# Where one weight's loads, its split and the table reads stand in a fused attention, MoE and feed-forward kernel

## The chip, the cores and the metric

The kernel runs on one core of one Trainium2 chip. The metric is the device time of one execution in microseconds (us). The core has a matrix engine (TensorE, PE in the profile), three others that compute (VectorE or DVE, ScalarE or ACT, GpSimd or POOL) and SyncE (SP), which only issues transfers. Each works through its own program in order, and they meet at semaphores. A letter q behind an engine's name in a row (DVEq, PEldq) is its sequencer: table reads, branches, waits.

## What is computed

Three stages follow each other. x, the output of one, is the input of the next.

```python
# attention: 4 batches, 8 heads, 576 positions, head size 64
mask_plain = (rel >= 0) & (rel < 32)                      # heads 0 to 3
mask_dil = (rel >= 0) & (rel < 128) & (rel % 4 == 0)      # heads 4 to 7
attn = softmax(where(mask, q @ k.T / 8, -1e9)); x = attn @ v   # x becomes [2304, 512]
# mixture of 8 experts, one for each token
logits = x @ w_gate + modality_bias[modality_id]
e_idx = argmax(logits); gate_w = softmax(logits)[e_idx]
x[mask] = gate_w[mask] * (relu(x[mask] @ w1[e]) @ w2[e])  # w1: [512, 1024], w2: [1024, 512]
# last stage: w_in [512, 2048], w_out [2048, 512]
h = x @ w_in
g = where(h >= 1, h, where(h <= -1, 0, (h + 1) ** 2 / 4))
out = g @ w_out
```

## The kernel before

**Attention.** A batch has four units of two heads (unit u: heads 2u and 2u+1; units 0 and 1 plain, 2 and 3 dilated). TensorE goes through steps of one unit: scores of the unit, transposes of the q and k of the *next* unit (`item`, L755 and L760), transposes of the probabilities and products with v of the unit before (L821, L843), and transposes of finished x. So in the step of unit 3 it needs q and k of unit 0 of the next batch. SP issues the loads of q and k (L405) and of v (L411 to L418) in one fixed order; before it loads a unit again it waits until TensorE has used it up. POOL stores x to DRAM: half of a batch (units 0 and 1, L633 and L635) once it is there, the other half (units 2 and 3, L640) at the batch's end.

**The first weight of the last stage,** w_in, is loaded in four chunks of 1 MB (`load_win`, L427), one in each of batches 1, 2 and 3 ahead of the last v of that batch's prefetch, and the fourth behind all. A float32 product is made of three products of parts, so each weight is split in a high part (rounded) and a low part (the rest). POOL splits w_in (`win_split`, L621 and L623) in 16 parts of 128x512, two instructions each: four parts at the start of batches 1 and 2 and eight at the start of batch 3, each time ahead of the stores of x of that batch.

**Routing.** VectorE works out each token's expert, a list of tokens sorted by expert (`sorted_tok`) and a small table `tbl` (tiles of each expert, first tile, place of an expert among the active ones, and so on). `route_done` tells that the table is complete. Engines read single numbers of it into registers with `value_load`.

**Experts.** Tokens go in tiles of 128 (here 18 in all, of two active experts). POOL gathers a tile's rows of x (`gather_x`, L649), TensorE transposes them (`x_transposed`, L905), ScalarE and VectorE write high and low part (`x_high`, `x_low`), TensorE computes h = relu(x w1) in two halves (`h_part`), transposes it (`h_transposed`, L931) and computes y (`y_part`). w1 and w2 of an expert are loaded by SP and split by ScalarE (`w1_high`, `w2_high`) and VectorE (`w1_low`, L1482; `w2_low`, L1487). The products are L919, L920 and L921 wherever they stand. While a tile is computed, x of the next is transposed (between the last `h_part` and the first `y_part`).

**Order around the change.** On TensorE the five table reads (L977, L978, L965 twice, L968) stand behind `route_done` and ahead of the first tile. VectorE goes over all eight experts, reads the tile count of each (L1516), and skips those with none. POOL's loop for tiles 2 and up waits for the last gather, copies the next column of the sorted list to `who`, waits until x is transposed, gathers.

**Last stage.** Six groups of 384 tokens; x is transposed, split (`y_high`, `y_low`, L1543) and multiplied with w_in and w_out. TensorE's first product waits for the split of all of w_in and for three `y_low`.

Of the kernel before, what the change touches and what calls it, by code (L numbers as in the profile page):

```python
# [27 lines left out]
ALU = mybir.AluOpType  # L28
AX = mybir.AxisListType.X

B, H, S, D = 4, 8, 576, 64
# [28 lines left out]
WIN_PARTS = 4  # L60
XUNITS = 10

P = 128
NT = N // P
# [45 lines left out]
def build(nc, q, k, v, mod, w_gate, mod_bias, w1, w2, w_in, w_out, out):  # L110
# [6 lines left out]
    with ctx:  # L117
# [279 lines left out]
        def _(sp):  # L397
# [39 lines left out]
            for b in range(1, B):  # L437
# [8 lines left out]
                load_win(b - 1)  # L446
                next_v(b, 3)
            load_win(KD - 1)
# [105 lines left out]
        def _(pool):  # L554
# [61 lines left out]
            def win_split(b):  # L616

                pool.wait_ge(win_in[b], 16)
                for i in range(WIN_PARTS):
                    fs = slice(i * (F2 // WIN_PARTS), (i + 1) * (F2 // WIN_PARTS))  # L620
                    nc.gpsimd.tensor_copy(win_h[:, b, fs], win_raw[:, b, fs]).then_inc(win_hi, 1)  # L621
                    pool.wait_ge(win_hi, b * WIN_PARTS + i + 1)
                    nc.gpsimd.tensor_tensor(win_l[:, b, fs], win_raw[:, b, fs], win_h[:, b, fs].bitcast(f32), ALU.subtract).then_inc(win_lo, 1)  # L623

            for b in range(B):
                xb = x_dram[b * S:(b + 1) * S, :]
                if b:
                    win_split(b - 1)
                if b == B - 1:
                    win_split(b)  # L630
# [4 lines left out]
                pool.dma_start(xb[whole:S, 0:DM // 2], xo_p[0:S - whole, PBLK - 1].rearrange("p h d -> p (h d)")).then_inc(xo_st[0], 16)  # L635
                pool.wait_ge(o_ev, HU * (b + 1))
# [17 lines left out]
            gather_x(sorted_tok[:, 2:3])  # L654
            pool.wait_ge(route_done, 1)
            n_tiles = pool.value_load(tbl[0:1, 4 * E:4 * E + 1], min_val=NT - 2, max_val=NT + E - 1)
            with pool.Fori(2, n_tiles) as i:
                number = nc.s_assert_within(i, 2, TB - 1, skip_runtime_bounds_check_because="there are at most TB tiles")
# [51 lines left out]
        def _(pe):  # L710
# [226 lines left out]
            def tile(t, split):  # L937
# [13 lines left out]
                x_transposed(t + 2)  # L951
                pe.wait_ge(ht_lo[0], done)
# [23 lines left out]
            pe.wait_ge(route_done, 1)  # L976
            n_tiles = pe.value_load(tbl[0:1, 4 * E:4 * E + 1], min_val=NT - 2, max_val=NT + E - 1)  # L977
            n_act = pe.value_load(tbl[0:1, 4 * E + 1:4 * E + 2], min_val=1, max_val=E)  # L978
            tiles0, tiles1, first1 = tiles_of(0), tiles_of(1), first_of(1)
            x_transposed(1)  # L980
            tile(0, 0)
# [318 lines left out]
        def _(dve):  # L1300
# [166 lines left out]
            nc.vector.tensor_copy(tbl[:, 6 * E + 3:8 * E + 3].rearrange("p (k a) -> p k a", k=2), by_active)  # L1467
# [47 lines left out]
            with dve.Fori(0, E) as e:  # L1515
                tiles = dve.value_load(tbl[0:1, bass.ds(e, 1)], min_val=0, max_val=NT)  # L1516
                with dve.If(tiles > 0):
                    act = dve.value_load(tbl[0:1, bass.ds(e + 3 * E, 1)], min_val=0, max_val=E - 1)
                    split = dve.snap(act * 4)
                    first = dve.value_load(tbl[0:1, bass.ds(e + E, 1)], min_val=0, max_val=NT + E - 1)  # L1520
                    tile(first, split)
                    with dve.If(tiles > 1):
                        with dve.Fori(1, tiles) as i:
                            tile(first + i, None)
                    for c in range(KD):
                        w1_low(c, split + 4)
# [65 lines left out]
```

## Time and profile before

| | us |
|---|---|
| time, median of 3 runs (lowest, highest) | 845.63 (843.98, 846.73) |
| the profiled execution, its own time | 848.18 |
| its span, first to last instruction | 846.1 |
| attention and routing, up to the first tile's first product | 158.5 |
| expert stage, to the first product of the last stage | 231.6 |
| last stage | 456.0 |

The profiled execution took 2.1 us around its span and lies 2.6 us above the median. A row of a view reads: start, duration, engine, line, operation, output<-inputs, shapes, and in square brackets how long the engine had stood idle and what released it. The chain of waits is the sequence of work that ended last, followed back from the end; there, "issue" is time in which nothing that the profile shows was waited for.

### The profile page before, as it was taken

The numbers are of one execution on the slowest core, as the hardware profiler recorded it, in microseconds if no ns is written. First come the engines' busy times: TensorE is split into PE (matmuls) and PEld (weight loads), VectorE is DVE, ScalarE is ACT, GpSimd is POOL, SyncE is SP. The second block draws the span as 40 slices with busy tenths as digits, with TensorE's granted clock in tenths as the row PEclk, the third lists the DMA queues.
The fourth block names the chain that finished last, engine by engine and source line by source line (L and its number), as shares of the span: only waits on it lengthen the run. The fifth ranks groups of instructions, "written<-read, shape, count | busy, mean of one in ns | idle before, by whom it ended". The sixth has DMA issues, their size and how long they took to land.

```text
span 846.1 us, 15554 instructions
## 1 busy us (share of the span) xinstructions
PE 791.7 (94%) x6042; PEld 682.1 (81%) x6043; DVE 360.1 (43%) x697; ACT 320.4 (38%) x623; POOL 115.6 (14%) x171
## 2 busy tenths in 40 slices
PE   5989993599999999998999999999999999999994
PEld 4868872488888888787988888888888888899993
DVE  3866857622212223425543434333443434353431
ACT  3656541422222224325543433333443334344331
POOL 2063371101101110141000200110011010101001
PEclk9999985699999999999999999999999999999998
DMA  9899934792222214912222422344343233101001
GB/s 175 186 225 237 231 94 119 272 151 37 41 46 50 32 43 110 207 44 63 100 101 104 174 103 100 141 162 138 130 163 127 100 127 114 41 1 38 1 0 38
DMA packets 89918, 92.36 MB, mean 109 GB/s; under 512 B 57776, under 2 KB 63688, under 8 KB 89352
## 3 DMA queue, kind: packets, MB, share of 16 engines
q1 hardware_dynamic: 79048, 71.91, 30.4%
q0 software_dynamic: 5344, 14.69, 8.4%
q10 hardware_dynamic: 5472, 4.99, 1.8%
q8 instruction: 39, 0.64, 0.3%
q14 instruction: 15, 0.12, 0.0%
HBM read 76.61 MB, written 14.96 MB: 108 GB/s over the span
## 4 chain that ended last, share of the span: by engine, by line
PE 89%; DVE 3%; issue 2%; ACT 1%; DMA 1%; DVEq 1%; POOL 0%; SPq 0%; ACTq 0%
PE bank L919 23%; PE bank L921 23%; PE bank L920 23%; PE bank L843 3%; PE bank L821 3%; PE bank L1018 2%; PE bank L1000 2%; PE bank L931 2%; PE bank L805 2%; PE bank L760 1%; PE bank L755 1%; PE bank L905 1%; DMA kn<-in_k 1%; PE bank L1030 1%; PE bank L774 1%
## 5 line engine op out<-in xcount | busy, mean ns | idle before, releaser
L1265 ACT ACTIVATE above<-bank,minus 128x384 f32<-128x384 f32 x96 | 55.8, 582 | 177.8 <-DVE ramp L1550 177.8
L1558 DVE TENSOR_TENSOR ramp<-ramp,above 128x384 f32<-128x384 f32 x96 | 53.6, 558 | 103.5 <-ACT ramp L1266 103.5
L1492 DVE TENSOR_TENSOR hT_l<-bank,hT_h 128x512 fp32r<-128x512 f32 x36 | 24.9, 691 | 141.9 <-ACT hT_h L1181 141.9
L1562 DVE TENSOR_TENSOR g_l<-ramp,g_h 128x384 fp32r<-128x384 f32 x96 | 53.6, 559 | 73.0 <-ACT g_h L1286 73.0
L1550 DVE TENSOR_SCALAR ramp<-bank 128x384 f32<-128x384 f32 x96 | 53.4, 556 | 66.8 <-PE bank L921 66.8
L1286 ACT ACTIVATE g_h<-ramp 128x384 fp32r<-128x384 f32 x96 | 50.4, 525 | 72.4 <-DVE ramp L1558 42.0
L919 PE MATMUL bank<-yT_a,win_h 128*128 128x384 f32 x192 | 65.3, 340 | 2.6 <-DVE yT_a L1543 2.6
L921 PE MATMUL bank<-yT_a,win_l 128*128 128x384 f32 x192 | 65.5, 341 | 0.0
L920 PE MATMUL bank<-yT_a,win_h 128*128 128x384 f32 x192 | 65.2, 340 | 0.0
L921 PE MATMUL bank<-yT_b,win_l 128*128 128x384 f32 x192 | 64.8, 338 | 0.0
L919 PE MATMUL bank<-yT_b,win_h 128*128 128x384 f32 x192 | 64.7, 337 | 0.0
L920 PE MATMUL bank<-yT_b,win_h 128*128 128x384 f32 x192 | 64.5, 336 | 0.0
L699 POOL DMA_INDIRECT out_tokens<-o_sb,tok_g x18 | 17.7, 982 | 320.9 <-ACT o_sb L1293 317.2
L919 PE MATMUL bank<-w_h,hT_h 128*128 128x512 f32 x144 | 59.6, 414 | 1.3 <-DVE hT_l L1492 1.3
L919 PE MATMUL bank<-w_h,xT_h 128*128 128x512 f32 x144 | 58.8, 408 | 1.4 <-DVE xT_l L1378 1.4
L1266 ACT ACTIVATE ramp<-ramp,half 128x384 f32<-128x384 f32 x96 | 58.2, 606 | 0.0
L919 PE MATMUL bank<-wo_h,g_h 128*128 128x512 f32 x144 | 58.0, 403 | 0.0
L919 PE MATMUL bank<-w_h,g_h 128*128 128x512 f32 x144 | 57.4, 399 | 0.0
L921 PE MATMUL bank<-w_h,xT_l 128*128 128x512 f32 x144 | 57.1, 396 | 0.0
L921 PE MATMUL bank<-w_h,g_l 128*128 128x512 f32 x144 | 57.0, 396 | 0.0
L920 PE MATMUL bank<-w_l,xT_h 128*128 128x512 f32 x144 | 56.9, 395 | 0.0
L920 PE MATMUL bank<-w_l,g_h 128*128 128x512 f32 x144 | 56.8, 394 | 0.0
(236 smaller groups left out, 1623.0 us busy)
## 6 DMA issues: line engine op xcount, KB each, us to landing
sw<-in_moe_w SPq DMA_DIRECT2D x64, 512.0 KB, 5.4
raw<-in_moe_w SPq DMA_DIRECT2D x16, 512.0 KB, 6.3
y_sorted<-y_sb ACTq DMA_DIRECT2D x19, 256.0 KB, 2.5
qn<-in_q SPq DMA_DIRECT2D x32, 144.0 KB, 3.5
kn<-in_k SPq DMA_DIRECT2D x32, 144.0 KB, 3.8
yraw<-y_sorted SPq DMA_DIRECT2D x6, 768.0 KB, 6.6
win_raw<-in_moe_w_in SPq DMA_DIRECT2D x4, 1024.0 KB, 7.5
vn<-in_v SPq DMA_DIRECT2D x32, 80.0 KB, 4.2
```

Of the source, the lines that this page charges most:

```text
L821: last = pe.transpose(bank[bk][0:nk, i * P:i * P + rows], pr[0:rows, j * nk:(j + 1) * nk], ident[0:rows, 0:rows])
L843: last = pe.matmul(bank[4 + h][PQ * g:PQ * g + PQ, j * (D + 1):(j + 1) * (D + 1)], PT[h][0:nk, c0:c0 + PQ], vt, start=True, stop=True)
L919: pe.matmul(dst, ah, bh, start=start, stop=False)
L920: pe.matmul(dst, ah, bl, start=False, stop=False)
L921: return pe.matmul(dst, al, bh, start=False, stop=stop)
L1265: nc.scalar.activation(above[f % 2], u_bank[f % 3][:, 0:TG], ACT.Relu, bias=minus1).then_inc(r_done, 1)
L1266: nc.scalar.activation(ramp[f % 2], ramp[f % 2], ACT.Square, bias=half, scale=0.5).then_inc(sq_done, 1)
L1286: nc.scalar.activation(g_h[f % 2], ramp[f % 2], ACT.Copy).then_inc(gh_done, 1)
L1492: nc.vector.tensor_tensor(hT_l[:, cs, :].rearrange("p c t -> p (c t)"), bank[3 + half_][:, :], hT_h[:, cs, :].rearrange("p c t -> p (c t)" ...
L1550: nc.vector.tensor_scalar(ramp[f % 2], u_bank[f % 3][:, 0:TG], -1.0, 1.0, ALU.max, ALU.min).then_inc(c_done, 1)
L1558: nc.vector.tensor_tensor(ramp[f % 2], ramp[f % 2], above[f % 2], ALU.add).then_inc(g_done, 1)
L1562: nc.vector.tensor_tensor(g_l[f % 2], ramp[f % 2], g_h[f % 2].bitcast(f32), ALU.subtract).then_inc(gl_done, 1)
```

## The change

1. SP: all four chunks of w_in are loaded behind the last load of q, k and v, that is in batch 3.
2. POOL: no splits in batches 1 and 2. In batch 3, parts 0 to 3 stand ahead of the first store of x and parts 4 to 7 behind it, ahead of the second store. Parts 8 to 15 stand in the expert stage, one behind each gather of tiles 2 to 9. These eight gathers are written out: they read the list's column directly, without the copy and without the wait for the gather before. The loop takes the tiles from 10 on.
3. TensorE: the five table reads stand inside the first tile, behind the transposes of the next x and ahead of the first `y_part`. The first transposes and `h_part` no longer stand behind `route_done`.
4. VectorE: the loop goes over the active experts only (two table reads for each in place of three, and none for an empty one); the number of active experts is read once ahead of it. One write of the table is waited for (L1467).

```diff
@@ SP
-                load_win(b - 1)
                 next_v(b, 3)
-            load_win(KD - 1)
+            for c in range(KD):
+                load_win(c)
@@ POOL
+            def win_split(n):
+                b, i = n // WIN_PARTS, n % WIN_PARTS
+                if i == 0:
+                    pool.wait_ge(win_in[b], 16)
+                fs = slice(i * (F2 // WIN_PARTS), (i + 1) * (F2 // WIN_PARTS))
+                nc.gpsimd.tensor_copy(win_h[:, b, fs], win_raw[:, b, fs]).then_inc(win_hi, 1)
+                pool.wait_ge(win_hi, n + 1)
+                nc.gpsimd.tensor_tensor(win_l[:, b, fs], win_raw[:, b, fs], win_h[:, b, fs].bitcast(f32), ALU.subtract).then_inc(win_lo, 1)
             for b in range(B):
-                if b:
-                    win_split(b - 1)
                 if b == B - 1:
-                    win_split(b)
+                    for n in range(WIN_PARTS):
+                        win_split(n)
                 pool.wait_ge(o_ev, HU * b + 4)
...
+                if b == B - 1:
+                    for n in range(WIN_PARTS, WIN_EARLY):
+                        win_split(n)
                 pool.wait_ge(o_ev, HU * (b + 1))
...
             gather_x(sorted_tok[:, 2:3])
+            loop_from = 2 + KD * WIN_PARTS - WIN_EARLY
+            assert loop_from <= NT - 2
+            for number in range(2, loop_from):
+                pool.wait_ge(xtr_done, number + 1)
+                gather_x(sorted_tok[:, number + 1:number + 2])
+                pool.sem_inc(who_in, 1)
+                win_split(WIN_EARLY + number - 2)
             pool.wait_ge(route_done, 1)
-            with pool.Fori(2, n_tiles) as i:
+            with pool.Fori(loop_from, n_tiles) as i:
@@ TensorE
-            def tile(t, split):
+            def tile(t, split, between=lambda: None):
...
                 x_transposed(t + 2)
+                between()
                 pe.wait_ge(ht_lo[0], done)
...
+            def load_table():
+                pe.wait_ge(route_done, 1)
+                table["n_tiles"] = pe.value_load(tbl[0:1, 4 * E:4 * E + 1], min_val=NT - 2, max_val=NT + E - 1)
+                table["n_act"] = pe.value_load(tbl[0:1, 4 * E + 1:4 * E + 2], min_val=1, max_val=E)
+                table["tiles0"], table["tiles1"], table["first1"] = tiles_of(0), tiles_of(1), first_of(1)
             x_transposed(1)
-            tile(0, 0)
+            tile(0, 0, load_table)
@@ VectorE
-            nc.vector.tensor_copy(tbl[:, 6 * E + 3:8 * E + 3].rearrange("p (k a) -> p k a", k=2), by_active)
+            then(nc.vector.tensor_copy(tbl[:, 6 * E + 3:8 * E + 3].rearrange("p (k a) -> p k a", k=2), by_active))
...
-            with dve.Fori(0, E) as e:
-                tiles = dve.value_load(tbl[0:1, bass.ds(e, 1)], min_val=0, max_val=NT)
-                with dve.If(tiles > 0):
-                    act = dve.value_load(tbl[0:1, bass.ds(e + 3 * E, 1)], min_val=0, max_val=E - 1)
+            active = dve.value_load(tbl[0:1, 4 * E + 1:4 * E + 2], min_val=1, max_val=E)
+            with dve.Fori(0, active) as a:
+                tiles = dve.value_load(tbl[0:1, bass.ds(a + (6 * E + 3), 1)], min_val=0, max_val=NT)
+                first = dve.value_load(tbl[0:1, bass.ds(a + (7 * E + 3), 1)], min_val=0, max_val=NT + E - 1)
```

How the order moves, in three places. On SP, the end of batch 1's prefetch and the start of batch 2's. vn_76 is v of unit 3, qn_65 and kn_69 are q and k of unit 0. Before:

```order
L418 DMA vn_75<-in_v 80x4x64 x2
L427 DMA win_raw<-in_moe_w_in 128x2048
L416 DMA vn_76<-in_v 48x4x64
L418 DMA vn_76<-in_v 80x4x64 x2
L416 DMA vn_76<-in_v 48x4x64
L418 DMA vn_76<-in_v 80x4x64 x2
L405 DMA qn_65<-in_q 96x6x64 x2
L405 DMA kn_69<-in_k 96x6x64 x2
```

The same place after the change:

```order
L419 DMA vn_75<-in_v 80x4x64 x2
L417 DMA vn_76<-in_v 48x4x64
L419 DMA vn_76<-in_v 80x4x64 x2
L417 DMA vn_76<-in_v 48x4x64
L419 DMA vn_76<-in_v 80x4x64 x2
L406 DMA qn_65<-in_q 96x6x64 x2
L406 DMA kn_69<-in_k 96x6x64 x2
```

The transfer of 1 MB no longer stands ahead of v of unit 3 and of q and k of the next batch; a row `L428 DMA win_raw<-in_moe_w_in 128x2048 x4` stands behind the last v of all.

On TensorE, from the last transpose of the routing to the first tile. Before:

```order
L915 MATMUL bank<-ident,gate 24x96
L977 TENSOR_LOAD tbl
L977 ISA x2
L978 TENSOR_LOAD tbl
...
L968 TENSOR_LOAD tbl
L968 ISA x2
L905 MATMUL bank<-ident,xt 128x128 x4
L919 MATMUL bank<-w_h,xT_h 128x512
```

After, the start of the tile and its middle:

```order
L926 MATMUL bank<-ident,gate 24x96
L916 MATMUL bank<-ident,xt 128x128 x4
L930 MATMUL bank<-w_h,xT_h 128x512
...
L916 MATMUL bank<-ident,xt 128x128 x4
L992 TENSOR_LOAD tbl
...
L980 TENSOR_LOAD tbl
L980 ISA x2
L930 MATMUL bank<-w_h,hT_h 128x512
```

The five reads moved from ahead of the first transposes of x to between the second ones and the first product with hT_h (y).

On VectorE, the head of the loop over experts. Before:

```order
L1515 UNCONDITIONAL_BRANCH
L1515 ISA
L1516 TENSOR_LOAD tbl
L1516 ISA x2
L1517 COMPARE_AND_BRANCH
L1518 ISA
L1518 TENSOR_LOAD tbl
L1518 ISA x2
L1520 ISA
L1520 TENSOR_LOAD tbl
```

After:

```order
L1532 TENSOR_LOAD tbl
L1532 ISA x2
L1533 UNCONDITIONAL_BRANCH
L1533 ISA
L1534 TENSOR_LOAD tbl
L1534 ISA x2
L1535 ISA
L1535 TENSOR_LOAD tbl
```

The read and the branch that an empty expert takes part in (L1516, L1517) are gone from the loop; one read stands ahead of it.

## Rows read from the trace of the kernel before

**Rows 1.** The page, clock granted to TensorE in 40 slices of 21.2 us, in tenths.
```profile
PEclk9999985699999999999999999999999999999998
```

**Rows 2.** A wait of TensorE: engine, line, releaser, us in total, times, longest.
```profile
PE bank L919 <- DVE yT_a L1543: 2.6, 1, 2.6
```

**Rows 3.** Timeline of SP in attention: start, us, engine, line, issue.
```profile
47.02 0.61 SPq L427 DMA_DIRECT2D win_raw<-in_moe_w_in  x1
...
48.30 2.56 SPq L418 DMA_DIRECT2D vn<-in_v  x2
...
96.95 1.26 SPq L418 DMA_DIRECT2D vn<-in_v  x2
```

**Rows 4.** Chain of waits in batch 2: start, us, what; L805 begins each step.
```profile
85.84 0.83 PE bank L805 x48
...
92.51 0.82 PE bank L805 x36
```

**Rows 5.** Timeline of TensorE, 54 to 67 us.
```profile
54.91 1.00 PE L805 MATMUL bank<-KT,QT 64*64 64x80 f32 x48
59.21 0.71 PE L755 MATMUL bank<-ident,qn 96*128 96x96 f32 x6 [3.30 <-DMA kn<-in_k]
...
66.03 1.01 PE L805 MATMUL bank<-KT,QT 64*64 64x96 f32 x36
```

**Rows 6.** Timeline of all engines around the first tile, 149 to 172 us.
```profile
152.49 3.49 DVE L1482 TENSOR_TENSOR w_l<-raw,w_h 128x1024 fp32r<-128x1024 f32 x3
...
157.78 0.69 DVE L1378 TENSOR_TENSOR xT_l<-bank,xT_h 128x512 fp32r<-128x512 f32 x1 [1.80 <-ACT xT_h L1169]
...
166.98 0.50 PE L919 MATMUL bank<-w_h,hT_h 128*128 128x512 f32 x1
...
171.12 0.50 PE L919 MATMUL bank<-w_h,hT_h 128*128 128x512 f32 x1 [0.29 <-DVE hT_l L1492]
```

**Rows 7.** Chain of waits ahead of the first transposes of x.
```profile
153.28 2.72 issue
```

**Rows 8.** The first table read on TensorE's sequencer (count, ns, start): its line's instructions.
```profile
L977 PEldq TENSOR_LOAD <-tbl x1: 484/484/484, 152.5 to 152.5; - x1
```

**Rows 9.** TensorE's sequencer at line 953, and TensorE at work in the third tile.
```profile
L953 PEldq EVENT_SEMAPHORE  x2: 51/51/51, 177.7 to 190.0; - x2
...
192.51 0.48 PE L919 MATMUL bank<-w_h,hT_h 128*128 128x512 f32 x1
```

**Rows 10.** POOL: the subtraction of a split (min, median, max ns), gathers alone and beside VectorE.
```profile
L623 POOL TENSOR_TENSOR win_l<-win_raw,win_h x16: 1261/1268/1276, 54.7 to 124.5; 128x512 fp32r<-128x512 f32 x16
...
328.56 0.97 POOL L649 DMA_INDIRECT xt<-x_tokens,who  x1 [7.06 <-PE bank L905]
...
340.65 1.22 DVE L1487 TENSOR_TENSOR w_l<-raw,w_h 128x1024 fp32r<-128x1024 f32 x1
...
340.84 1.88 POOL L649 DMA_INDIRECT xt<-x_tokens,who  x1 [6.77 <-PE bank L905]
```

**Rows 11.** Timeline at the second active expert: ScalarE's and VectorE's first split of w2.
```profile
336.96 1.05 ACT L1177 ACTIVATE w_h<-raw 128x1024 fp32r<-128x1024 f32 x1
...
338.90 1.23 DVE L1487 TENSOR_TENSOR w_l<-raw,w_h 128x1024 fp32r<-128x1024 f32 x1 [3.74 <-ACT w_h L1177]
```

**Rows 12.** Timeline at the end of the expert stage.
```profile
386.22 1.57 ACT L1247 ACTIVATE yT_a<-bank 128x512 fp32r<-128x512 f32 x3 [0.91 <-PE bank L1030]
...
388.08 1.89 DVE L1543 TENSOR_TENSOR yT_a<-bank,yT_a 128x512 fp32r<-128x512 f32 x3 [1.94 <-ACT yT_a L1247]
```

**Rows 13.** Chain of waits there: VectorE's last table read, products at both clocks.
```profile
387.11 0.30 DVEq L1516
...
391.05 0.17 PE bank L920
...
392.54 0.32 PE bank L920
```

**Rows 14.** SP's wait for the table, behind its wait for the last store of x.
```profile
SPq L453 <- DVE tbl L1426: 5.8, 1, 5.8
```

More of the change, by code:

```diff
@@ L60 @@
 WIN_PARTS = 4
+WIN_EARLY = 2 * WIN_PARTS
 XUNITS = 10
@@ L614, in bias_by_token @@
                 nc.gpsimd.tensor_tensor(bias_of, bias_of, bias_0, ALU.add).then_inc(bias_done, 1)
[L616 to L623, printed above, removed]
+            def win_split(n):
[6 more added lines that the diff above has]
+                nc.gpsimd.tensor_tensor(win_l[:, b, fs], win_raw[:, b, fs], win_h[:, b, fs].bitcast(f32), ALU.subtract).then_inc(win_lo, 1)
             for b in range(B):
                 xb = x_dram[b * S:(b + 1) * S, :]
-                if b:
-                    win_split(b - 1)
                 if b == B - 1:
-                    win_split(b)
+                    for n in range(WIN_PARTS):
+                        win_split(n)
                 pool.wait_ge(o_ev, HU * b + 4)
@@ L654, in _ @@
             gather_x(sorted_tok[:, 2:3])
+            loop_from = 2 + KD * WIN_PARTS - WIN_EARLY
[5 more added lines that the diff above has]
+                win_split(WIN_EARLY + number - 2)
             pool.wait_ge(route_done, 1)
             n_tiles = pool.value_load(tbl[0:1, 4 * E:4 * E + 1], min_val=NT - 2, max_val=NT + E - 1)
-            with pool.Fori(2, n_tiles) as i:
-                number = nc.s_assert_within(i, 2, TB - 1, skip_runtime_bounds_check_because="there are at most TB tiles")
+            with pool.Fori(loop_from, n_tiles) as i:
+                number = nc.s_assert_within(i, loop_from, TB - 1, skip_runtime_bounds_check_because="there are at most TB tiles")
                 pool.wait_ge(x_in, number * 16)
@@ L974, in more_tiles @@
                         tile(first + i, None)
[L976 to L979, printed above, removed]
+            table = {}
+            def load_table():
[3 more added lines that the diff above has]
+                table["tiles0"], table["tiles1"], table["first1"] = tiles_of(0), tiles_of(1), first_of(1)
             x_transposed(1)
-            tile(0, 0)
+            tile(0, 0, load_table)
+            n_tiles, n_act, tiles0, tiles1, first1 = (table[k] for k in ("n_tiles", "n_act", "tiles0", "tiles1", "first1"))
             more_tiles(0, tiles0)
@@ L1514, in _ @@
             w1_low(KD - 1, 0)
-            with dve.Fori(0, E) as e:
-                tiles = dve.value_load(tbl[0:1, bass.ds(e, 1)], min_val=0, max_val=NT)
-                with dve.If(tiles > 0):
-                    act = dve.value_load(tbl[0:1, bass.ds(e + 3 * E, 1)], min_val=0, max_val=E - 1)
[L1519 to L1526, printed above, removed]
+            active = dve.value_load(tbl[0:1, 4 * E + 1:4 * E + 2], min_val=1, max_val=E)
+            with dve.Fori(0, active) as a:
+                tiles = dve.value_load(tbl[0:1, bass.ds(a + (6 * E + 3), 1)], min_val=0, max_val=NT)
+                first = dve.value_load(tbl[0:1, bass.ds(a + (7 * E + 3), 1)], min_val=0, max_val=NT + E - 1)
+                split = dve.snap(a * 4)
+                tile(first, split)
+                with dve.If(tiles > 1):
+                    with dve.Fori(1, tiles) as i:
+                        tile(first + i, None)
+                for c in range(KD):
+                    w1_low(c, split + 4)
             def wo_low(c):
```

## The prediction

> **What bounds the kernel now.** TensorE does. Its clock row on the page [rows 1] shows where it is not at full rate: slices 6 to 8 (106 to 169 us: attention's last step, the routing and the first expert tile). Shorter losses do not show in slices of 21 us. So I read the page for where TensorE is cold or idle, then its list of waits for who ends them, and then the chain of waits at each such place. In the expert and last stages its products follow each other without a gap, so work moved off other engines there is worth nothing. There are four places where time is lost, and the change touches each.
>
> (a) In batch 1's step of unit 3 TensorE stands 3.30 us for kn, the k of batch 2's first unit [rows 5]. This step lasts 66.03 - 54.91 = 11.12 us; the same step one batch later lasts 92.51 - 85.84 = 6.67 us [rows 4, 5]. The excess of 4.45 us is the wait plus work at half clock behind it. Ahead of this kn in SP's order stands a transfer of 1 MB of w_in [rows 3].
>
> (b) The gather of the first x has landed at 153.28, but TensorE transposes it only 2.72 us later [rows 7]: it is reading the table, from 152.5 on [rows 8], so until 156.0, 3.4 us for five reads.
>
> (c) At the second active expert VectorE starts the first low part of w2 at 338.90, though ScalarE had its high part at 336.96 + 1.05 = 338.01 [rows 11]. In the 0.89 us between, VectorE's sequencer reads its table.
>
> (d) At the end of the expert stage TensorE stands 2.6 us for the last of the three y_low [rows 2]. VectorE starts them at 388.08, though ScalarE's first copy was there at about 386.8 (three copies from 386.22 in 1.57 us); its last table read, for an empty expert, began at 387.11 [rows 12, 13]. Behind this wait TensorE's products take 0.32 us each in place of 0.17 for a while [rows 13].
>
> **The change part by part.**
>
> *SP: w_in behind all other loads.* The transfer's own issue, 0.61 us and 0.05 to the next, goes from ahead of kn: 0.66 us. The two issues of v right behind it took 2.56 us where such a pair takes 1.26 [rows 3], because the queue was full: 1.30 us more. Those 1.96 us are what SP alone gives. The bytes go too, 1 MB in front of kn on the same transfer engines, so its landing can move by more than its issue, up to the whole wait of 3.30 us. I take 2.6, between 1.96 and 3.30. Below, if the transfers and not the issues had set the pace in another way, only the 0.66 us is sure. Then the clock. Of the excess of 4.45, 1.15 us is not wait but slower work; with a wait of 0.7 us in place of 3.30 I expect the clock to stay up, as it does through the steps of slices 4 and 5 [rows 1], so 1.0 comes back (ends: 0 and 1.15). Term: **3.6 us, between 0.66 and 4.45**. It stays: from here to the routing TensorE has no other wait for a load. The other chunks stood ahead of loads that TensorE did not wait for, so they give nothing.
>
> What is late next? All four chunks are now issued at about 100 to 105 us, behind the last v. POOL needs chunk 0 for batch 3's first parts, and its two stores of x stand behind these. SP waits for both stores before it loads the first w1; before the change the last store has landed 5.8 us before the table is there [rows 14], so there are 5.8 us of slack. Batch 3 has eight parts as before, and one of the two stores now stands in their middle instead of behind them. It costs nothing; with the slack used up, each further us of delay costs one.
>
> *TensorE: table reads.* Without them the transposes start at about 153.4 instead of 156.0. VectorE's part, x_low, cannot follow all the way: it stands behind three w1_low that end at 152.49 + 3.49 = 155.98, so it moves from 157.78 to about 156.1 [rows 6], 1.7 us. The awaited write of the table adds 0.1. So the first tile starts 1.6 us sooner. The reads then cost what they do not hide in the tile. TensorE's sequencer runs ahead of its array: in the third tile it stood behind the transposes of the next x, where the reads now are, at 190.0, and the first product of y ran at 192.51 [rows 9], a lead of 2.5 us. Reads of 3.4 us put the first product of y back by 0.9. Of these, the 0.29 us that TensorE waits for VectorE in the middle of y anyway [rows 6] are absorbed: 0.6. Term: 1.6 - 0.6 = **1.0 us**. Ends: 1.6 if all is hidden; 1.6 - 3.4 + 0.3 = -1.5 if the sequencer had no lead at all, which [rows 9] speaks against.
>
> *POOL: parts in the expert stage.* The gather of tile 2 is issued right after the transposes in tile 0, and its split part runs beside VectorE's third w2_low, which is on the path to the second half of y. The one overlap of this kind in the trace: a w2_low begun at 340.65 keeps its usual 1.22 us, and the POOL gather that begins inside it takes 1.88 us, where one alone takes 0.97 [rows 10]. So POOL pays, and I put VectorE's cost at nothing; the bound is the whole subtraction, 1.27 us [rows 10], so the first tile's term can be -0.3. In the other seven tiles nothing waits for POOL before the next tile's gather, and VectorE splits no weight.
>
> The Trainium skill speaks against this place: SBUF — State Buffer, section "Who interferes with whom", says that a VectorE instruction with two inputs in SBUF and a GpSimd instruction that reads SBUF exclude each other, and that the one issued first makes the other wait to its end. By it the subtraction, if it starts some 0.3 us ahead of the third w2_low, holds it for up to 1 us, and the first tile's term would be 0 instead of 1.0. The rows have only the order in which VectorE came first.
>
> *VectorE: active experts only.* At the second expert the sequencer no longer reads two empty ones and the third number: the first w2_low can start with its input, at 338.05: 0.85 us. The later steps of that tile hang on VectorE one behind the other, so it reaches TensorE. Term: **0.85** (0.5 to 0.9). At the end, y_low 1 can start at 386.8, and the third must wait for ScalarE's third copy at 386.22 + 1.57 = 387.79, so it ends at about 388.45 instead of 388.08 + 1.89 = 389.97: **1.5 us** (1.3 to 1.6). TensorE's wait falls from 2.6 to 1.1 us. The half clock that follows it cost about ten products at 0.15 us, 1.6 us in all, before they are fast again [rows 13]. I take it as gone: **1.6** (0 to 1.6).
>
> Sum: 3.6 + 1.0 + 0.85 + 1.5 + 1.6 = 8.55 us: the span goes from 846.1 to 837.5, the profiled execution's own 848.18 to 839.6. That execution's own time is 2.55 us above the median of the runs. The waits named are in the program's order and not in that execution alone, so from the median it is 845.63 - 8.55 = 837.1 us.
>
> **The rivals.**
>
> *The clock falls all the same.* Both clock terms rest on waits of about 1 us not lowering it. For it: the page's clock is already below full in slice 6 [rows 1], 106 to 127 us, where TensorE's list shows no long wait. Against it: it stays full in slices 4 and 5, where each step also waits for the other engines a little. Then 1.0 + 1.6 are missing: 839.7.
>
> *The load of kn comes hardly sooner.* SP issues without a gap all through attention; if its many small transfers set the pace and not their bytes, 1 MB costs hardly more than its one issue. Then 3.6 becomes 0.66 and the time is 840.0. Against it: the 2.56 us right behind the 1 MB.
>
> *The reads and the lock bite in the first tile.* The sequencer's lead there is shorter and w2_low is held: the term of 1.0 becomes -1.0, and the time 839.1.
>
> *The gains are eaten later* (within 0.3%): two of the three above together, 842 to 844.
>
> *Slower: the in-order POOL queue.* The second store of batch 3 stands behind parts 4 to 7, and these behind the landing of chunk 1, which is now issued together with the three others instead of a batch earlier. SP's first w1 load waits for that store, and the first tile for w1. It decides once the store lands over 5.8 us [rows 14] later than now. To outweigh 8.55 and end 2.9 us above 845.63 it must be 17 us late: 848.5. Against it: behind the last v nothing but stores of x shares the transfer engines with the four chunks.
>
> **How the numbers follow.** The forecast, all terms within their nearer halves: 0.45, 837.1. The clock: 0.18. The kn rival: 0.13. The first tile: 0.10. Two together: 0.10. Slower: 0.04. A measurement of this kernel can tell about 0.3%, 2.5 us, from no change. Faster by more: 0.86; within: 0.10; slower: 0.04. Low end of the range: all terms at their upper ends, 4.45 + 1.6 + 0.9 + 1.6 + 1.6 = 10.15 give 835.5, and 1.5 for the spread of the runs: 834.0. High end: the single rivals and half of the pairs, 842.
>
> **What would show it.** In the profile after: TensorE's wait for kn near 59 us under 1.3 us, and the step of unit 3 in batch 1 near 7 us; the first product of the first tile 1.6 us closer to the landing of the first gather; the first w2_low of the second expert starting within 0.1 us of its input; y_low ending within 0.8 us of ScalarE's third copy, TensorE's wait there near 1.1 us and products of 0.17 us behind it. Wrong would be: a w2_low over 1.3 us in the first tile, SP waiting for a store of x behind the table, or a new dent in the clock row.

## The result and the profile after

| | us, median (lowest to highest) | ratio, 95% interval |
|---|---|---|
| before, 4 executions | 846.18 (843.98 to 848.88) | |
| after, 4 executions | 837.76 (835.83 to 838.85) | 0.9896, 0.9875 to 0.9916 |

The profiled execution of the changed kernel took 838.85 us, its span 837.1 (before: 846.1). By stage the 9.0 us are: 7.2 up to the first product of the first expert tile (158.52 to 151.31), 1.0 in the expert stage, 0.8 in the last stage. Lines of the code moved by 11 behind SP's and POOL's part: L805 is L816, L755 is L766, L919 is L930.

TensorE's timeline at batch 1's step of unit 3 (start us, us, engine, line, operation, out<-in, count, idle before and its releaser), as [rows 5]:

```profile
54.24 1.00 PE L816 MATMUL bank<-KT,QT 64*64 64x80 f32 x48
57.80 1.22 PE L766 MATMUL bank<-ident,qn 96*128 96x96 f32 x6 [2.56 <-DMA kn<-in_k]
58.81 1.49 PE L832 MATMUL bank<-ident,probs 128*80 128x128 f32 x6
...
65.01 1.01 PE L816 MATMUL bank<-KT,QT 64*64 64x96 f32 x36
```

SP's timeline ahead of it, as [rows 3]:

```profile
43.86 2.73 SPq L419 DMA_DIRECT2D vn<-in_v  x2
...
47.29 2.11 SPq L419 DMA_DIRECT2D vn<-in_v  x2
...
52.98 1.05 SPq L406 DMA_DIRECT2D kn<-in_k  x2
```

The wait is 2.56 us in place of 3.30, and the step 10.77 in place of 11.12. Pairs of v still take over 2 us with no w_in among them: such a pair is no sign of the 1 MB. kn is issued 1.2 us sooner, where the prediction had 1.96 for the issue.

Where did the rest come from? The same view by stretches (from:to, length, TensorE busy, granted clock, DMA share, GB/s), first of after:

```profile
118.00:130.00 12.00, 8.21 (x115) 0.97 0.36 99
130.00:140.00 10.00, 0.55 (x2) 0.50 0.18 58
...
150.00:160.00 10.00, 8.69 (x30) 0.67 1.17 345
```

and of before:

```profile
118.00:130.00 12.00, 11.62 (x120) 0.66 0.20 61
130.00:140.00 10.00, 3.08 (x17) 0.50 0.21 49
...
150.00:160.00 10.00, 2.59 (x8) 0.50 0.66 235
```

In before the clock fell to half (1.2 of 2.4 GHz) at 121.8 us, 14 us ahead of the rank products of the routing (L900, now L911); in after at 129.2, 1.3 us ahead of them. TensorE's timeline has them, first of before, then of after:

```profile
135.94 0.40 PE L900 MATMUL bank<-oneh,tri 96*96 96x192 bf16 x1 [2.90 <-DVE oneh L1408]
```

```profile
130.49 0.39 PE L911 MATMUL bank<-oneh,tri 96*96 96x192 bf16 x1 [2.90 <-DVE oneh L1425]
```

Batch 3 began 1.0 us sooner. Its last step began only 0.65 us sooner (111.49 against 112.14): the step of its first unit had taken 0.55 us longer, which is not explained. The rank products came 5.45 us sooner, so 4.8 us are this fall of the clock. I had no term for it. Nothing that the change touches lies in that stretch on TensorE.

The first tile, TensorE's timeline:

```profile
147.75 1.12 PE L916 MATMUL bank<-ident,xt 128*128 128x128 f32 x4 [3.58 <-DMA xt<-x_tokens,sorted_tok]
151.31 0.79 PE L930 MATMUL bank<-w_h,xT_h 128*128 128x512 f32 x1 [2.44 <-DVE xT_l L1395]
```

The transposes now wait for the gather and for nothing else. The first gather's issue on POOL and the tile's first product in before, and the gather in after:

```profile
149.89 1.06 POOL L649 DMA_INDIRECT xt<-x_tokens,sorted_tok  x1 [19.22 <-DVE sorted_tok L1457]
...
158.52 0.80 PE L919 MATMUL bank<-w_h,xT_h 128*128 128x512 f32 x1 [1.41 <-DVE xT_l L1378]
```

```profile
144.44 1.06 POOL L653 DMA_INDIRECT xt<-x_tokens,sorted_tok  x1 [16.20 <-DVE sorted_tok L1474]
```

From the gather to the first product it is 6.87 us in place of 8.63. The second tile's first product, before and after:

```profile
173.97 0.39 PE L919 MATMUL bank<-w_h,xT_h 128*128 128x512 f32 x1
```

```profile
167.72 0.40 PE L930 MATMUL bank<-w_h,xT_h 128*128 128x512 f32 x1
```

From the gather to there it is 23.28 us in place of 24.08. POOL and VectorE in the first tile:

```profile
160.66 1.56 POOL L653 DMA_INDIRECT xt<-x_tokens,sorted_tok  x1 [10.29 <-PE bank L916]
162.24 0.62 POOL L623 CAST win_h<-win_raw 128x512 fp32r<-128x512 f32 x1
162.94 2.15 POOL L625 TENSOR_TENSOR win_l<-win_raw,win_h 128x512 fp32r<-128x512 f32 x1
```

```profile
160.18 1.23 DVE L1504 TENSOR_TENSOR w_l<-raw,w_h 128x1024 fp32r<-128x1024 f32 x1
...
162.52 1.43 DVE L1504 TENSOR_TENSOR w_l<-raw,w_h 128x1024 fp32r<-128x1024 f32 x1
163.87 0.68 DVE L1509 TENSOR_TENSOR hT_l<-bank,hT_h 128x512 fp32r<-128x512 f32 x1
164.78 1.40 DVE L1504 TENSOR_TENSOR w_l<-raw,w_h 128x1024 fp32r<-128x1024 f32 x1 [0.23 <-ACT w_h L1194]
```

The subtraction takes 2.15 us where it took 1.27 [rows 10]; two w2_low take 1.43 and 1.40 where they take 1.23 otherwise.

The second expert, ScalarE and then VectorE, as [rows 11]:

```profile
330.76 1.05 ACT L1194 ACTIVATE w_h<-raw 128x1024 fp32r<-128x1024 f32 x1
```

```profile
331.84 1.23 DVE L1504 TENSOR_TENSOR w_l<-raw,w_h 128x1024 fp32r<-128x1024 f32 x1 [2.88 <-ACT w_h L1194]
```

Its first w2_low starts 0.03 us behind its input (331.81). The end of the expert stage, all engines, as [rows 12]:

```profile
379.24 1.57 ACT L1264 ACTIVATE yT_a<-bank 128x512 fp32r<-128x512 f32 x3 [0.91 <-PE bank L1047]
...
379.87 1.89 DVE L1559 TENSOR_TENSOR yT_a<-bank,yT_a 128x512 fp32r<-128x512 f32 x3 [0.72 <-ACT yT_a L1264]
...
381.90 0.41 PE L930 MATMUL bank<-yT_a,win_h 128*128 128x384 f32 x1 [1.39 <-DVE yT_a L1559]
...
382.15 0.33 PE L931 MATMUL bank<-yT_a,win_h 128*128 128x384 f32 x1
382.32 0.34 PE L932 MATMUL bank<-yT_a,win_l 128*128 128x384 f32 x1
```

The wait fell from 2.62 to 1.39 us, and the products behind it follow each other by 0.17. SP's waits, as [rows 14]:

```profile
SPq L453 <- DMA x_tokens<-xo_d: 24.8, 1, 24.8
...
SPq L454 <- DVE tbl L1443: 2.8, 1, 2.8
```

Of the 5.8 us of slack for the store of x 2.8 are left; it still binds nothing.

### The profile page after: what moved, and what is told of

It reads as the page before. It is cut to its first block, busy times and chain, and to the rows that moved or that the text cites. A ratio compares the mean times of both kernels' runs of the same rounds, so it can differ in the third digit from the quotient of the medians.

```text
span 837.1 us, 15457 instructions
## 1 busy us (share of the span) xinstructions
PE 784.9 (94%) x6042; PEld 674.8 (81%) x6043; DVE 360.8 (43%) x697; ACT 320.1 (38%) x623; POOL 117.2 (14%) x163
## 4 chain that ended last, share of the span: by engine, by line
PE 85%; DVE 5%; ACT 3%; issue 2%; SPq 2%; DMA 1%; ACTq 0%; POOL 0%; DVEq 0%
PE bank L930 23%; PE bank L932 23%; PE bank L931 22%; PE bank L854 2%; PE bank L832 2%; PE bank L1035 2%; PE bank L1017 2%; PE bank L942 2%; DMA kn<-in_k 1%; PE bank L766 1%; PE bank L816 1%; SPq L419 1%; PE bank L1047 1%; PE bank L771 1%; PE bank L916 1%
## 5 line engine op out<-in xcount | busy, mean ns | idle before, releaser
L930 PE MATMUL bank<-yT_a,win_h 128*128 128x384 f32 x192 | 64.7, 337 | 1.4 <-DVE yT_a L1559 1.4
L930 PE MATMUL bank<-yT_b,win_h 128*128 128x384 f32 x192 | 64.6, 337 | 0.0
L930 PE MATMUL bank<-w_h,xT_h 128*128 128x512 f32 x144 | 58.9, 409 | 2.4 <-DVE xT_l L1395 2.4
L930 PE MATMUL bank<-w_h,hT_h 128*128 128x512 f32 x144 | 59.7, 415 | 1.0 <-issue 0.7
L930 PE MATMUL bank<-wo_h,g_h 128*128 128x512 f32 x144 | 58.0, 403 | 0.0
L930 PE MATMUL bank<-w_h,g_h 128*128 128x512 f32 x144 | 57.6, 400 | 0.2 <-DVE g_l L1578 0.2
```

The source lines that it names most:

```text
L930: pe.matmul(dst, ah, bh, start=start, stop=False)
```

## The experiments

Each verdict is against executions of the kernel before on the same chip. Their medians, 846.8 to 847.9 us, span single executions from 843 to 856, wider than the four of the first measurement; so below the trace says where a change acts, and the ratio (with its 95% interval) how much it is worth on average. Ratios of two variants are compared by these intervals as well.

### Each part alone, and the loads put back

SP and POOL alone is the diff's first four pieces, the table its next three, VectorE's loop its last two. The fourth kernel is the changed one with

```diff
+                load_win(b - 1)
                 next_v(b, 3)
-            for c in range(KD):
-                load_win(c)
+            load_win(KD - 1)
```

> The kernel before with only the order of SP's loads and POOL's split parts changed. Theory A (this part caused both what attention gained: 1.0 us at the start of batch 2, and the half clock that begins at 129.2 instead of 121.8 us, 4.4 us): 4.5 to 5 us faster than before, less up to 1 us for POOL's part in the first tile, so 840.5 to 841.5 us; the half clock begins near 129 us. Rival B (where the clock falls in attention's tail has nothing to do with the change, it differs between executions): 0 to 1 us faster, and half clock from 122 or 129 by chance, the same chance as in the two runs below. The wait for kn near 59 us stays above 2 us by both.

Measured: 845.60 us, ratio 0.9975 (0.9946 to 1.0003), which alone is not clear of no change. The half clock began at 120.8 us, and the mean granted clock of its executions, 0.971, is that of the kernel before. TensorE did not wait for kn at all, which neither theory had: its step of unit 3 began at 58.94 us, 4 us later than in before.

> The kernel before with only TensorE's table reads moved into the first tile. Theory A: attention as before, half clock from 121.8 us on; from the issue of the first gather to the first product 6.9 us in place of 8.6; of these 1.7 us the first tile gives back about 0.2, since POOL's subtraction isn't there to hold a w2_low: 1.5 us faster, 844.1. Rival B: the clock's fall near 122 us differs from run to run, and this profile can show 129. Rival C (the reads cost what they give): within 0.5 us of before.

Measured: 847.20 us, ratio 0.9979 (0.9955 to 1.0003). Not clear of no change either. From the first gather's issue to the first product it is 6.74 us, to the second tile's first product 23.07; in before 8.63 and 24.08.

> The kernel before with only VectorE's loop over active experts. Theory A: 0.8 us at the second expert and 1.2 us at y_low, and 0 to 1.6 us of clock behind it: 2.0 to 3.6 us faster, 842 to 843.6; wait for yT_a near 1.4 us, products of 0.17 us behind it; attention as before with the half clock from 121.8 us on. Rival B as above. Rival D (the clock behind yT_a rises and falls on its own): wait 1.4 us and products of 0.32 us behind it all the same, 2.0 us faster.

Measured: 845.81 us, ratio 0.9964 (0.9931 to 0.9996). Its profiled execution took 852.75 us, some 7 of them more than the others' in the expert stage. TensorE's timeline behind the expert stage, first of SP and POOL alone:

```profile
391.12 0.66 PE L930 MATMUL bank<-yT_a,win_h 128*128 128x384 f32 x1 [2.63 <-DVE yT_a L1554]
391.57 0.52 PE L931 MATMUL bank<-yT_a,win_h 128*128 128x384 f32 x1
391.89 0.52 PE L932 MATMUL bank<-yT_a,win_l 128*128 128x384 f32 x1
```

and of VectorE's loop alone:

```profile
395.58 0.41 PE L919 MATMUL bank<-yT_a,win_h 128*128 128x384 f32 x1 [1.39 <-DVE yT_a L1542]
395.83 0.34 PE L920 MATMUL bank<-yT_a,win_h 128*128 128x384 f32 x1
396.01 0.34 PE L921 MATMUL bank<-yT_a,win_l 128*128 128x384 f32 x1
```

The wait of 1.39 us leaves the clock up, that of 2.6 does not. This holds in every profile here: the five without the loop over active experts show a dip to half clock there, the nine with it none. Rival D is out. The last stage itself, from this first product to the end, takes 455.1 to 455.2 us in the nine and 456.0 to 456.7 in the five: the dip costs 0.8 to 1.6 us.

> The changed kernel with the four loads of w_in back at their old places among SP's loads (POOL's parts stay where the change put them). If the loads' place is what helped attention: about 5.4 us slower than the changed kernel, 843, batch 2's first step from 66.0 us and the half clock from 121.8 us. If the place of POOL's parts is what helped: 0 to 1 us slower than the changed kernel, 838 to 839, half clock from 129 us. If neither (rival B): 838, and the clock falls at either time.

Measured: 843.22 us, ratio 0.9953 (0.9929 to 0.9978). kn was waited for 3.43 us in batch 1 and another 1.76 in batch 2, batch 3 began at 94.44 us, and yet the half clock began only at 129.0. With the old order of loads it fell late, with the new order alone early (120.8): rival B stands, and theory A of the fall is refuted. The time is as the loads' place would have it: the changed kernel's mean ratio, below, is 0.9918, 3.0 us less, with 2.5 either way.

The product of the three parts' ratios is 0.9918, 7.0 us; their intervals together leave about 4 us either way.

### The changed kernel again

> The changed kernel once more, unaltered. Of its three parts alone the chip gave 2.0, 1.8 and 1.6 us (ratios 0.9975, 0.9979 and 0.9964, which multiply to 0.992), the first measurement of all together 0.9896. Theory P (the parts add up, the rest was the execution's own clock): ratio 0.990 to 0.993, granted clock spread between 0.966 and 0.978 as for the kernel before, and the half clock can begin at 121 us too. Theory Q (together they keep the clock up in attention's tail): ratio 0.988 to 0.990, and the clock 0.975 or more in nearly every execution.

Measured: 843.46 us, ratio 0.9941 (0.9914 to 0.9969). The half clock began at 127.6 us. Its profiled execution (848.89 us) spent 8.6 us more between the second tile and the last stage than the third measurement's, with waits for a gather and for ScalarE; no figure of that stretch is taken from it. The profile of VectorE's loop alone has such a stretch too, 3.4 us of it one wait for a gather: executions differ by more than the clock.

> The changed kernel a third time, unaltered. Theory P (the parts add up and the first measurement's 8.4 us held some 3 us of the executions' own clock): ratio 0.992 to 0.995. Theory Q (the first measurement was the kernel's own): ratio 0.988 to 0.991. In its profile TensorE waits 1.4 us for yT_a and its products behind it take 0.17 us each by both; batch 2 starts at 61.7 to 65.6 us.

Measured: 838.91 us, ratio 0.9886 (0.9857 to 0.9916). By the ratio alone this is theory Q. But its profile shows what Q excludes, a clock of 0.971 and the early fall:

```profile
118.00:130.00 12.00, 11.39 (x120) 0.65 0.16 52
130.00:140.00 10.00, 3.63 (x19) 0.50 0.26 60
```

The three measurements, weighted by their 4, 12 and 6 executions, give 0.9918, the last two alone 0.9923; the product of the parts was 0.9918. So it fits that the parts add up, within those 4 us, and the change is worth about 7 us on average; the three gave 8.4, 3.3 and 9.0 by their medians (5.0 by the ratio in the second). What decides whether the clock falls near 122 or near 129 stays open. The change is not needed for the late fall and does not ensure it: the changed kernel does both, and of two variants of the kernel before (below, kn ahead) one fell late, at 125.2 us and 5 us ahead of its rank products, while the other dipped for 3.4 us at 122.8 and fell for good at 129.6. Whether the change makes the late fall more frequent was not measured; its part in attention, alone, left the mean clock where it was (0.971).

### What makes kn late

The changed kernel, and the kernel before, with q and k of batch 2's first unit ahead of the last loads of v (in the kernel before also ahead of w_in):

```diff
             for b in range(1, B):
-                next_qk(b, 0)
+                if b != 2:
+                    next_qk(b, 0)
...
+                if b == 1:
+                    next_qk(2, 0)
                 next_v(b, 3)
```

> The changed kernel with the four loads of q and k for batch 2's first unit ahead of the last six loads of v of batch 1 in SP's order. Theory (kn is late because SP issues one transfer behind the other without a gap, some 0.6 us each, and bytes have little to do with it): kn is issued about 3.7 us sooner, at 49.3 us, lands before TensorE asks, the step of unit 3 in batch 1 takes 6.7 us in place of 10.8, batch 2 starts near 61 us: 3 to 4 us faster than the changed kernel. Rival (the transfers set the pace, all batch 2's loads are late and the wait comes back at the next unit): batch 2's second step waits as long, 0 to 1 us faster.

Measured: 836.88 us, ratio 0.9901 (0.9864 to 0.9937), six executions; the changed kernel on the same chip had 0.9941, so it is 3.4 us faster by the ratios, 6.6 by the medians, with intervals that overlap. No wait for kn; TensorE:

```profile
55.03 1.00 PE L819 MATMUL bank<-KT,QT 64*64 64x80 f32 x48
...
61.73 1.01 PE L819 MATMUL bank<-KT,QT 64*64 64x96 f32 x36
```

> The kernel before with nothing changed but the four loads of q and k for batch 2's first unit, ahead of the first load of w_in and of the last six loads of v of batch 1. Theory (SP's queue of issues makes kn late and takes in whatever the start of the execution had lost or won): the step of unit 3 in batch 1 takes 6.7 us in place of 11.1 in every execution; batch 2 starts near 61.7, 63.8 or 65.6 us, as TensorE's clock first rose at 13, 20 or 29 us, instead of 66.0 to 66.8 always: 0.4 to 4.3 us faster than before, 2 us in the median, with a wider spread. Rival (the 1 MB of w_in, now ahead of v only, and the transfers make the next unit's loads late): the wait comes back in batch 2, no gain.

Measured: 844.97 us, ratio 0.9974 (0.9950 to 0.9998). Batch 2 began at 62.09, as the theory has it, but then:

```profile
81.74 1.00 PE L808 MATMUL bank<-KT,QT 64*64 64x80 f32 x48
85.60 1.22 PE L758 MATMUL bank<-ident,qn 96*128 96x96 f32 x6 [2.86 <-DMA kn<-in_k]
...
93.74 0.99 PE L808 MATMUL bank<-KT,QT 64*64 64x96 f32 x36
```

The wait came back one batch later, clock and all: 12.0 us for the step. By the ratio 2.2 us were gained nevertheless. The last kernel makes room in both batches (`if b == 1: next_qk(b, 0)` at the head, `if b + 1 < B: next_qk(b + 1, 0)` ahead of the load of w_in).

> The kernel before with q and k of the next batch's first unit ahead of the load of w_in and of the last six loads of v in batch 1 and in batch 2 as well (with batch 1 alone the wait for kn came back one batch later, 2.9 us at 85.6 us, the step there 12.0 us). Theory (what TensorE waits for is a place in SP's queue, which runs without a gap, and a place that is found in both batches suffices): both steps of unit 3 take 6.7 us, batch 3 starts 26.3 us behind batch 2's start, near 88 to 92 us as the first rise of the clock has it; 2 to 4 us faster than before. Rival (the queue is so far behind that the wait comes back in batch 2 or 3 at another unit, since the two loads of w_in take 1.7 us each of the queue's time): batch 3 starts at 92 us as before, within 2 us of before.

Measured: 845.21 us, ratio 0.9974 (0.9950 to 0.9998). Both steps of unit 3 took 6.7 us (54.73 to 61.42, 82.51 to 89.18), but waits moved to unit 2 of batches 2 and 3, 1.40 and 1.10 us:

```profile
69.77 0.69 PE L763 MATMUL bank<-ident,qn 72*128 72x72 f32 x8 [1.40 <-DMA kn<-in_k]
```

The theory held for the steps and for batch 3's start (89.18), the rival for the waits that came back; the time, 2.2 us less by the ratio, lies where the two meet. Together these starts (us, from TensorE's and SP's timelines) tell how the stage works:

| kernel | batch 0, unit 2 | kn issued | wait for kn | batch 2 | batch 3 |
|---|---|---|---|---|---|
| before | 23.07 | 54.16 | 3.30 | 66.03 | 92.34 |
| table alone | 23.10 | 54.97 | 3.37 | 66.08 | 92.40 |
| active alone | 20.79 | 53.80 | 3.19 | 66.75 | 93.06 |
| loads of w_in back | 23.25 | 55.09 | 3.43 | 66.29 | 94.44 |
| after | 20.97 | 52.98 | 2.56 | 65.01 | 91.33 |
| parts later | 21.08 | 51.98 | 1.43 | 61.75 | 88.06 |
| SP and POOL alone | 25.70 | 52.82 | none | 65.67 | 91.99 |
| after, again | 25.53 | 53.55 | none | 65.56 | 91.88 |
| after, third | 25.60 | 52.66 | none | 65.92 | 92.24 |
| useless products (below) | 25.39 | 52.10 | none | 65.61 | 91.93 |
| kn first on after | 21.14 | 46.83 | none | 61.73 | 88.04 |

TensorE reaches batch 0's unit 2 near 21, 23 or 25.6 us, the changed kernel alone at 20.97, 25.53 and 25.60: the scores of unit 1 just ahead took 1.01 us in the first case (after, 15.62) and 1.84 in the others (before, 16.29; after again, 16.26). With the old order of loads (the first four profiles) kn is issued at 54.5 us in the mean, and batch 2 starts at 66.0 to 66.8 us whether unit 2 was reached at 20.8 or at 23: what the start won is waited away. With the new one (the next six) kn is issued at 52.7 in the mean, 1.8 sooner. Where TensorE starts late it then reaches the step of unit 3 at 58.8 to 59.2 us and never waits for kn; its own pace sets batch 2 at 65.6 to 65.9. Only the early executions gained more at batch 2: 1.0 us in after, 4.3 in "parts later", where the wait of 1.43 us left the clock up and the step took 8.24 us. No profile shows a late start with the old order.

### POOL's parts one tile later

The changed kernel with `loop_from = 3 + ...`, and in the loop `if number > 2: win_split(WIN_EARLY + number - 3)`.

> The changed kernel with POOL's parts in the expert stage one tile later (tiles 3 to 10), so that none runs beside the first tile's three w2_low. Theory (POOL's subtraction and VectorE's w2_low lengthen each other): the first tile's w2_low take 1.23 us each in place of 1.43 and 1.40, the first tile lasts 0.3 to 0.7 us less, and nothing else moves. Rival (the excess is from something else, such as the transfers of the gather): w2_low of 1.4 us in the first tile again and no gain.

Measured: 841.71 us, ratio 0.9933 (0.9904 to 0.9962), the changed kernel on the same chip 0.9941: the same within the noise. VectorE in the first tile:

```profile
159.75 1.22 DVE L1505 TENSOR_TENSOR w_l<-raw,w_h 128x1024 fp32r<-128x1024 f32 x1
...
162.02 1.23 DVE L1505 TENSOR_TENSOR w_l<-raw,w_h 128x1024 fp32r<-128x1024 f32 x1 [0.25 <-ACT w_h L1195]
```

The theory holds for the durations: POOL's part lengthens them. From the first gather to the second tile it is 23.06 us; in the changed kernel 23.28, 23.48 and 23.28, and 23.12 with the loads of w_in back, where the overlap is as well. So the overlap costs TensorE 0.1 to 0.4 us, at or below the low end of what was expected, too little for the whole time to show.

### Useless products in TensorE's idle time, and all together

```diff
+            def warm(n):
+                for _ in range(n):
+                    pe.matmul(bank[6][:, 0:P], ident, ident, start=True, stop=True)
+
+            warm(6)
             pe.wait_ge(oh_done, 1)
```

and warm(30) ahead of the sorting products, warm(12) and warm(8) around the first x_transposed.

> The changed kernel with 56 products of no use (ident times ident, 128 columns, into a bank that nobody reads) where TensorE stands idle: 6 ahead of the rank products, 30 ahead of the sorting products, 12 ahead of the first transposes of x, 8 behind them. Theory (the first tile's half clock is a consequence of TensorE's idle time in the routing): the half clock ends before the first tile or does not begin; the transposes of x take 0.6 us in place of 1.1 and the first tile's products 0.4 in place of 0.63 us a pair from the start: 2 to 3 us faster than the changed kernel, 5 where the clock does not fall in attention's tail either. Rival (half clock holds for some time once it is there whatever TensorE does): no gain, or up to 2 us slower, where the useless products at half clock run into the awaited ones.

Measured: 841.83 us, ratio 0.9933 (0.9906 to 0.9960), the clock 0.99 in the mean of the profiled execution. The changed kernel on the same chip had 0.9941: of the 2 to 3 us expected the whole time shows 0.7 by the ratios, 1.6 by the medians, neither clear of noise. TensorE (each product counts twice):

```profile
149.71 0.65 PE L921 MATMUL bank<-ident,xt 128*128 128x128 f32 x4
150.19 1.95 PE L911 MATMUL bank<-ident 128*128 128x128 f32 x16
153.08 0.50 PE L936 MATMUL bank<-w_h,xT_h 128*128 128x512 f32 x1 [0.93 <-DVE xT_l L1403]
153.41 0.39 PE L937 MATMUL bank<-w_l,xT_h 128*128 128x512 f32 x1
```

The first tile runs at full clock from its first product, and from gather to second tile it takes 21.48 us, 1.8 less. That much the theory has right; the rival's steady half clock is out. More was not to be had there: with fast products TensorE waits 1.5 us for VectorE's low parts of w.

> The changed kernel with all three of the study's edits: q and k of batch 2's first unit ahead of the last v, 56 useless products in TensorE's idle time around the routing, POOL's parts from tile 3 on. Theory (they act at different places and add up): from the first gather to the second tile 21.3 us in place of 23.3, batch 2's start 0.0 to 3.3 us sooner: 3 to 5 us faster than the changed kernel, about 838 median, 832 at best. Rival (the useless products only move the half clock elsewhere, and the start absorbs the rest): within 1 us of the changed kernel.

Measured: 835.58 us, ratio 0.9856 (0.9828 to 0.9884), six executions: the fastest kernel here, 12.3 us less than before by the medians. The changed kernel of the third measurement, on the same chip, had 838.91 us and 0.9886, so 3.3 or 2.5 us are the study's edits; the intervals overlap. Its clock stayed up through attention and the rank products and was at half only from 139.5 to 146.3 us, ahead of the first tile's first product (148.28). From gather to second tile it took 22.52 us all the same, not 21.3: TensorE waited 0.57 us for ScalarE's h_sb, which it did not with the useless products alone, and 1.59 for w2_low; why h_sb came late is open. Batch 2 at 61.84 and batch 3 at 88.16 are as the theory has it.

## Why the prediction came out as it did

The 837.1 us were forecast and 837.76 measured. That they lie so near is in part luck: one term of the sum was too large, and an event that it does not contain filled the gap.

- **SP and the stall in batch 1 (3.6 us, 0.66 to 4.45): mis-sized.** The step that failed is "The waits named are in the program's order and not in that execution alone", on which "I take 2.6, between 1.96 and 3.30" and the 1.0 for the clock rest. The issue of kn came 1.8 us sooner in the mean, near the 1.96. But in four of the six profiles with the new order TensorE comes to kn so late that there is no wait, and against before's 92.34 batch 3 starts 0.1 to 1.0 us sooner in five of them, 4.3 in the sixth. The whole part, with POOL's cost in it, was worth 2.1 us (-0.3 to 4.6). In the profiled pair the wait of 2.56 us is twice the 1.3 that I had named as the sign. I read the 2.56 us of a pair of v as the work of the 1 MB ahead; pairs of v take 2.1 and 2.7 us without it too. So the rival "the load of kn comes hardly sooner" was right on that sign, and wrong in its 0.66 for the issue.
- **The clock.** "The clock falls all the same" was right for this place in the profiled pair (1.49 us for the group behind the wait of 2.56) and wrong for y_low. What I did not see is that it has two places to fall in attention's tail. I had taken the end of slice 5 as fixed; over the executions of both kernels it is not.
- **The first tile (1.0): right in sum.** From gather to second tile 24.08 to 23.28 us is 0.8 (0.6 to 0.8 in its other profiles). Four profiles with the old first tile (before, VectorE's loop alone, the two with kn ahead) give 23.45 to 24.77, the more the longer the half clock lasts into the tile, so the 0.8 is good to half a microsecond. The start came 1.76 us sooner (1.6 forecast). The reads then cost more than the 0.6 forecast: with the table alone 8.63 - 6.74 = 1.9 us were won ahead of the first product and 1.0 was left at the second tile, so 0.9. POOL's part took another 0.1 to 0.4, where I had put VectorE's cost at nothing.
- **The lock.** VectorE's third w2_low (162.52 to 163.95) and POOL's subtraction (from 162.94) overlap. Had POOL stood until 163.95 and then taken its 1.27, it would have ended at 165.22; it ended at 165.09. The fourth w2_low (from 164.78), had it stood until then, would have taken 0.31 more; it took 0.17 more. With VectorE's loop and table reads as before (SP and POOL alone) the fourth begins 0.61 us ahead of the subtraction's end and takes 0.47 more; in the second measurement it is 0.45 and 0.30. The third w2_low's own 0.20 go with POOL's CAST, which began 0.28 us ahead of it and overlaps it by 0.34. So the one that comes second waits for nearly all of what is left of the other. The Trainium skill, "SBUF — State Buffer", section "Who interferes with whom", has such a pair of instructions exclude each other; the trace agrees with it to about 0.15 us. The feared hold of 1 us did not come about, as the gather before took 1.56 us and VectorE's third w2_low began ahead of the subtraction. A w2_low over 1.3 us, which I had named as a sign of being wrong, did come.
- **The second expert (0.85): right.** From ScalarE's h_sb to the transposes of its second half it is 5.26 us (330.27 to 335.53) in place of 6.05 (336.47 to 342.52): 0.8.
- **y_low (1.5) and its clock (1.6): right in kind.** The wait fell by 1.23 us. The three y_low take 0.63 each back to back from 379.87 and end 0.95 us behind ScalarE's third copy, not 0.66, so that VectorE itself is what is late there. My own rows gave that: three y_low from 386.8 on take 1.89 us and end at 388.7, not 388.45, which makes the term 1.3. The clock stayed up, in all nine profiles with the loop against none of the five without, and the last stage shows 0.8 to 1.6 us for it. This and the second expert, alone, gave 3.05 us (0.3 to 5.8) of 3.95.
- **Slower: the POOL queue.** It used 3.0 of the 5.8 us of slack and nothing more.

The terms as measured by parts, 2.1 + 1.8 + 3.0, make 6.9 us against 8.55 forecast; the other 1.5 of the first measurement's 8.4 us are how its four executions of each kernel fell out, the clock's fall among it. The profiled pair alone would have hidden this: 4.8 of its 9.0 us are a fall of the clock at a time that both kinds of kernel show.

## What to carry to other kernels

A queue that issues without a gap is a bound of its own: in this one, what one place gave back was waited for in part at the next. Moving the megabyte loads out of it was worth 2.1 us alone and a better order 2.2; with both, TensorE no longer waited for batch 2's kn (two profiles). A wait seen in one execution is worth its length only in executions in which the waiting engine arrives as early. Before a difference between two traces is put down to a change, look for it in the traces of kernels that lack the change, and add up the parts by ratios over many executions.

## What was not expected of the hardware

- TensorE comes up to its full rate at the start of an execution early or late, so batch 0's third unit starts near 21, 23 or 25.6 us (20.97, 25.53, 25.60 in three executions of the changed kernel).
- In attention's tail the clock fell at 127.6 to 129.2 us or at 121.6 in the changed kernel, and in those of the study at two places of the work, 12 to 15 us or 1 to 5 us ahead of the rank products; where it fell late or not at all, the stretch from batch 3's last step to these products took 19 to 20 us, otherwise 21.5 to 24.
- 56 small products in idle time held the clock of the whole span at 0.976 to 0.992, where the unaltered kernel has 0.970 to 0.976 on the same chip.
